# A wait for the first query-and-key tile, put into the load queue of a fused attention, gating-MLP and channel-MLP kernel

**Trace summary.** How to read it: one execution, slowest core, us unless ns; L and a number is a source line. 1 busy time by engine, 2 the same in 40 slices (tenths; PEclk the granted TensorE clock), 3 DMA queues, 4 the chain that set the end, 5 groups by cost and what they waited for, 6 DMA issues and landing times.

```text
span 1337.1 us, 25168 instructions
## 1 busy us (share of the span) xinstructions
PE 1298.9 (97%) x9792; PEld 1163.0 (87%) x9792; DVE 697.1 (52%) x1213; ACT 556.9 (42%) x1147; POOL 235.4 (18%) x293
## 2 busy tenths in 40 slices
PE   5999999999999997999999999999899999999998
PEld 4898889889988996889898899898799899999997
DVE  7759246723953457555645645454653444444434
ACT  4534333433333436555545554444433333333332
POOL 5412111210221146100000000004710111001110
PEclk9999999999999998999999999999999999999999
DMA  9224303420431248455345435336514552255421
GB/s 317 63 74 124 119 1 88 120 79 2 118 97 36 67 142 290 141 185 186 138 161 207 176 116 189 150 117 222 220 46 191 205 201 100 114 200 205 181 95 56
DMA packets 107537, 185.20 MB, mean 139 GB/s; under 512 B 46432, under 2 KB 54752, under 8 KB 107168
## 3 DMA queue, kind: packets, MB, share of 16 engines
q1 hardware_dynamic: 96624, 148.19, 32.9%
q0 software_dynamic: 10800, 35.40, 7.1%
HBM read 112.77 MB, written 70.78 MB: 137 GB/s over the span
## 4 chain that ended last, share of the span: by engine, by line
PE 85%; DVE 6%; DMA 3%; ACT 2%; issue 2%; SPq 2%; POOL 1%; DVEq 0%; ACTq 0%; POOLq 0%
PE ps L1206 18%; PE ps L1207 18%; PE ps L1208 17%; PE ps L1388 8%; PE ps L1386 8%; PE ps L1387 8%; PE ps L1248 1%; DMA c_raw<-in_w_c 1%; PE ps L1223 1%; DMA qk_in<-in_qkv 1%; PE ps L1233 1%; PE ps L1377 1%; DMA c1w_raw<-in_w_c 1%; POOL gt L673 1%; SPq L570 1%
## 5 line engine op out<-in xcount | busy, mean ns | idle before, releaser
L1386 PE MATMUL ps<-u_items,c1w 128*128 128x256 f32 x848 | 241.0, 284 | 9.2 <-DVE u_items L1133 6.5
L1388 PE MATMUL ps<-u_items,c1w 128*128 128x256 f32 x848 | 240.7, 284 | 0.0
L1387 PE MATMUL ps<-u_items,c1w 128*128 128x256 f32 x848 | 240.6, 284 | 0.0
L1206 PE MATMUL ps<-c,hid 128*128 128x512 f32 x576 | 229.5, 398 | 1.6 <-DVE hid L1151 1.5
L1207 PE MATMUL ps<-c,hid 128*128 128x512 f32 x576 | 227.3, 395 | 0.0
L1208 PE MATMUL ps<-c,hid 128*128 128x512 f32 x576 | 224.5, 390 | 0.0
L1141 DVE TENSOR_TENSOR prods<-prods 128x512 f32<-128x512 f32 x72 | 54.8, 761 | 273.7 <-ACT prods L951 273.7
L1386 PEld LDWEIGHTS ps<-u_items,c1w 128*128 128x128 f32 x848 | 162.6, 192 | 20.6 <-DVE u_items L1133 4.7
L1387 PEld LDWEIGHTS ps<-u_items,c1w 128*128 128x128 f32 x848 | 162.6, 192 | 9.2
L1388 PEld LDWEIGHTS ps<-u_items,c1w 128*128 128x128 f32 x848 | 162.5, 192 | 0.0
L1208 PEld LDWEIGHTS ps<-c,hid 128*128 128x128 f32 x576 | 108.4, 188 | 24.9
(11 more groups left out here) (145 smaller groups left out, 2776.3 us busy)
## 6 DMA issues: line engine op xcount, KB each, us to landing
items_d<-u_items SPq DMA_DIRECT2D x63, 512.0 KB, 3.5
u_items<-items_d SPq DMA_DIRECT2D x43, 512.0 KB, 9.9
qk_in<-in_qkv SPq DMA_DIRECT2D x36, 512.0 KB, 3.9
late_items<-items_d SPq DMA_DIRECT2D x20, 512.0 KB, 12.5
zx_raw<-x SPq DMA_DIRECT2D x36, 256.0 KB, 3.1
xu<-x SPq DMA_DIRECT2D x36, 256.0 KB, 2.9
u_d<-xu SPq DMA_DIRECT2D x36, 256.0 KB, 3.2
part_d<-o_sb POOLq DMA_DIRECT2D x36, 256.0 KB, 2.8
```

Of the source, the lines that this page charges most:

```text
L1206: nc.tensor.matmul(outs, lh, rh, start=first, stop=False)
L1386: nc.tensor.matmul(o, hi, u[:, 0, c], start=first and c == 0, stop=False, skip_group_check=True)
L1387: nc.tensor.matmul(o, hi, u[:, 1, c], start=False, stop=False, skip_group_check=True)
L1388: last = nc.tensor.matmul(o, lo, u[:, 0, c], start=False, stop=stop and c == 1, skip_group_check=True)
```

**Old kernel.**

- time, median of 3 runs: 1338.07 us (1336.97 to 1338.65)
- the profiled execution's own time / its span: 1338.79 us / 1337.1 us
- TensorE matmul busy: 1298.9 us, 97% of the span
- weight load / VectorE / ScalarE / GpSimd busy: 1163.0 / 697.1 / 556.9 / 235.4 us
- granted TensorE clock, mean: 0.996
- bytes moved: 185.20 MB, mean 139 GB/s

**Computes.**

```python
scores = scale * np.matmul(q_c, k_c.transpose(0, 1, 2, 4, 3))      # chunks of 64
attn = np.exp(scores - np.max(scores, axis=-1, keepdims=True))
attn = attn / (np.sum(attn, axis=-1, keepdims=True) + 1e-09)
x = np.matmul(attn, v_c)                                           # -> (B, S, 512)

h = np.maximum(x @ w_in, 0.0)                                      # 512 -> 1024
u, v = h[..., :512], h[..., 512:]
v_n = (v - mu) / np.sqrt(var + 1e-06)
v_s = np.einsum('ts,bsd->btd', w_spatial, v_n) + b_spatial[None, :, None]
x = (u * v_s) @ w_out

u = x + (x.transpose(0, 2, 1) @ U @ V).transpose(0, 2, 1)
out = u + np.maximum(u @ w_ch1, 0.0) @ w_ch2                       # 512 -> 2048 -> 512
```

**Change tried.** After it has issued the load of tile 0's queries and keys, SyncE waits until that load has landed; then it goes on with the other loads in the same order as before.

```diff
             load_qk(0, 0)
+            sp.wait_ge(qk_landed[0], 16)
             load_qk(0, 1)
             load_v(0, 0)
             for half in (1, 0):
                 cols = slice(half * DM, (half + 1) * DM)
                 sp.dma_start(wi_raw[:, :, cols], w_in[:, :, cols]).then_inc(weights_landed[1 - half], 16)
                 load_qk(0, 3 - half)
                 load_v(0, 2 - half)
```

**Effect.** The edit hardly moved the run time (+0.24%).

The changed kernel takes 1341.7 us (1340.63 to 1343.0) against 1338.42 us (1336.97 to 1339.65) of the kernel before on the same chip: a ratio of 1.0024, 95% interval 1.0015 to 1.0034, so 3.2 us more (2.0 to 4.6). The profiled execution took 1341.49 us, its span is 1339.8 us. In the busy times nothing moves by more than 2.1 us: TensorE 1301.0 us instead of 1298.9, VectorE 697.1 us as before.

What follows compares the result with a forecast made beforehand. The prediction took the first 24 us to be bound by transfers, up to tile 4's queries and keys. It added 1.8 us of delay to 1338.07 us, giving 1339.9 us, 8 times in 10 between 1338.1 and 1341.7 us.

Steps and rivals of the forecast that it cites:

- the hole in the stream of transfers: After tile 0's load, the next transfers are issued at 3.95 to 4.45 us instead of from about 1.3 us on.
- What the prediction hoped for: At the start, tile 0's queries and keys, landing at 4.45 us, would land up to 0.5 us earlier.
- the size of the hole: By 5.1 to 5.6 us, 0.48 to 0.65 MB less moved; at 350 GB/s, 1.4 to 1.9 us of transfer time lost.
- The first half of w_in: Weight load for which ScalarE waits 2.03 us: lands some 2 us later, holding the next softmax behind it.
- the delay is carried on: Behind tile 4's landing no tick waits for a transfer, so the delay, 1.8 us, reaches the end.
- The other side: Before tile 4, overlapping transfers slow each other: backlog no longer, first scores 0.5 us earlier, 1337.6 us; no separate chance given.

**Why the prediction was right in kind, and too small.**

The change makes the queue that issues all loads wait until tile 0's queries and keys have landed. The prediction was 1339.9 us, 1.8 us more than before, and the time is 1341.7 us, 3.3 us more by the medians (3.5 us more when it was run again). That is at the upper bound of the range given, which held without a margin, and slower by over 0.2%, to which the prediction had given 0.28.

- **The cause is the hole in the stream of transfers.** From 3.75 to 5.25 us the transfer engines move next to nothing, and from 2 to 15 us they move 3.36 MB instead of 4.47 MB, in a stage that is bound by them: the queries and keys come late tile after tile, TensorE's scores start 3.6, 2.7 and 2.5 us late at tiles 2, 3 and 4, and tile 4's land at 26.7 us instead of 24.2. A second wait of the same kind took the missing bytes from 1.11 to 2.07 MB and the time to 1344.2 us. Holding the queue for 4.6 us a little later, with some 2.8 MB issued and not yet moved, left no bytes missing and cost nothing (1337.85 us against 1338.11): a load issued 4.65 us later landed when it had landed before. So it is not the queue's lost time. Nor is it tile 1's late queries and keys: with the wait one issue later these were on time, 1.01 MB were missing all the same, and the kernel took 1341.3 us (a ratio of 1.0014, interval 1.0005 to 1.0023).
- **A wait in the issuing queue does not stop the transfer engines.** While the queue was held for 4.6 us over a backlog they went on at 340 and 348 GB/s. The Trainium skill's page "DMA: Bandwidth & Descriptors", section "Anatomy of one DMA" (on transfers issued by GpSimd, where these are issued by SyncE), says that a semaphore wait is taken on the issuing sequencer and that the transfer engines only consume their queues. The trace agrees. For overlapping a transfer with compute, the section "Rules for kernel authors" of the Trainium skill's page "DMA: Bandwidth & Descriptors" has the transfer issued early and its semaphore waited on late. The change waits early, in a queue that has other loads to issue, and costs 3.3 us.
- **What the prediction hoped for did not come.** Tile 0's landing was to gain up to 0.5 us when nothing ran beside it. From issue to landing it took 3.45 and 3.62 us in two profiles of the changed kernel, 3.57 us before and 3.48 us in another kernel with the other loads behind it: no gain shows.
- **The step that failed is the size of the hole.** The loss was put at 0.48 to 0.65 MB, or 1.4 to 1.9 us, counted up to the first byte after the wait, at 5.1 to 5.6 us, as if the stream then ran at once at 350 GB/s. By 5 us 0.47 MB were missing, as counted; another 0.58 MB went between 5 and 10 us, where the engines moved 239 GB/s at a share of 0.90 instead of 355 at 1.09. Before, the queue had put out 2.4 MB of work by 4.3 us; after the wait it begins with nothing ahead, one issue in 0.4 to 0.7 us. Of the 0.58 MB about half, 0.31 MB, is the lower share (0.95 us of busy time at the 326 GB/s that the engines moved before in each unit of it); for the rest the engines moved fewer bytes in the same busy time, and why was not tested. In busy time of the engines 2.4 us are lost up to 15 us, in bytes at 355 GB/s 3.1 us. The first half of w_in, expected some 2 us late, reached ScalarE 3.4 us late (13.29 us instead of 9.89). Putting the large transfer of w_in ahead of the values behind the wait did not get it back: 306 GB/s up to 10 us, but 279 up to 15, and again 1.06 MB missing.
- **That the delay is carried on was right.** The lateness was 2.5 and 3.3 us at tile 4's scores in two profiles of the changed kernel, and 3.1 us at 101 us and 3.0 us at 900 us in the one whose clock did not fall. At the end the spans are 2.7 and 1.3 us longer than that of the kernel before. The kernel that was held over a backlog and cost nothing loses 1.4 us of lateness against the same profile in the same last stage, so this drop is mostly that profile's own; the medians say 3.3 and 3.5 us.
- **The clock was not in the sum.** In one of the two profiles TensorE's granted clock was 0.57 of full speed from 34 to 38 us, that is at 1.2 GHz for most of it, after a pause of 1.50 us, and this put 1.5 us on the lateness. In the other the pause was 0.39 us and the clock 1.00; the two executions took 1341.5 and 1340.05 us. The pause alone does not decide it: with half of w_in issued ahead of the wait TensorE paused for 1.50 us as well, and the clock stayed at 1.00. How often it falls is open.
- **The other side** that the prediction named, that overlapping transfers slow each other down so that the hole is free, is not borne out: wherever more than 0.3 MB was missing the kernel was slower.
- **What stays open**: filling the hole, with half of w_in issued ahead of the wait, was to bring the old time back and did not (1341.1 and 1340.5 us). It delayed tile 1's scores by 3.4 and 4.3 us instead, and its lateness differed by 2.8 us between two profiles; how much of its time is still owed to missing bytes can't be told. Four placings of the wait and of w_in came out at 1.0014 to 1.0020 times the old time; the times alone don't separate them.

**What to carry to other kernels.**

Where a stage is bound by transfers, ask what a wait in the queue that issues them leaves in front of the transfer engines. Here a hold of 4.6 us over 2.8 MB issued and not yet moved cost nothing, and one of 3.0 us with only the 0.5 MB that it waited for cost 3.3 us, about its length. What has been issued must outlast the wait and the time to get going again. Count the bytes that are issued and not yet moved at the moment of the wait; and count the hole to where the stream is back at its full rate, not to its first byte. Giving the first transfer the memory to itself gained nothing that shows here, so look at how long it takes among the others before paying for that.

**What the runs showed of the hardware.**

- A transfer of 512 KB alone took 3.45 to 3.63 us from issue to landing in four profiles, with others behind it 3.48 to 3.75 us in six: nearly all of it is not waiting for the others. The Trainium skill's page "DMA: Bandwidth & Descriptors", section "Anatomy of one DMA", has a fixed 2.0 us and 436 GB/s, though for transfers issued by GpSimd; worked out from it, an estimate, that would be 3.2 us. The traces lie 0.2 to 0.4 us above this for SyncE's transfers alone.
- In the middle of a run of 32 small matmuls TensorE pauses, with no wait that the profile shows, while the transfer engines are full: 1.10 us before, 1.50 and 0.39 us in two executions of the same changed kernel. In all ten profiles the run goes on 2.4 to 2.6 us after a transfer of 16 KB has begun on the queue that the profile calls "instruction" (28.79 and 31.26 us before, 31.75 and 34.20 us, 31.21 and 33.83 us in the two executions). So the pause looks like a wait for instructions to be loaded, whose length depends on how soon TensorE gets there; no run changed this, and it is not shown.
